# Crossing counts behind a turning that goes gather by gather, one crossing table in the last step, last heads copied in chunks

### What is the reference?

```python
# attention: B, H, S, D = 2, 8, 768, 64
for t in range(S):
    state = gamma * state + outer(k[:, :, t], v[:, :, t])
    y[:, :, t] = scale * (q[:, :, t] @ state)
x = y as 1536 rows of 512

# layer 1: E = 8 experts, F = 1024; rows with x @ w_skip > 0 only
e = argmax(x @ w_gate1);  x += gate[e] * (relu(x @ w1[e]) @ w2[e])

# layer 2: every row; each expert takes its first `capacity` rows, the rest give 0
e = argmax(x @ w_gate2);  pos = number of earlier rows with the same e
out = gate[e] * (relu(x @ w1[e]) @ w2[e]) if pos < capacity else 0
```

### What does the change do?

- `first_in` becomes two semaphores, one for each of the two gathers. `turn_first` turns all four blocks of the first gather's rows, then waits for the second gather and turns its four.
- The crossing counts leave the end of layer 1 and stand behind `turn_first`, in place of two dummy matmuls (`keep_clock`, which issues full-size matmuls of zeros). A new semaphore `crossed` holds DVE before `find_fits`.
- Of the two crossing tables, the one for the last expert but one is built where both were, in the first job of layer 1, and the other at the start of the last step of layer 1.
- `choose_late` copies the logits out and computes `below` after the choice instead of before and within it.
- ACT copies the last attention step's heads in three chunks, and TensorE waits for each chunk.

```diff
--- before.py
+++ after.py
@@ -287,7 +287,8 @@
         y_half = sem("y_half")
         first_mapped = sem("first_mapped")
         first_ids = sem("first_ids")
-        first_in = sem("first_in")
+        first_in = [sem(f"first_in{t}") for t in range(2)]
+        crossed = sem("crossed")
         first_half = sem("first_half")
         late_placed = sem("late_placed")
         x_half_done = sem("x_half_done")
@@ -494,7 +495,8 @@
                         job = Job(layer, base, 0, t, a)
                         job.e = 2 * (t % (E // 2)) + a
                         if first and a == 1:
-                            hold(sp, first_in, n_win * 32)
+                            for t in range(2):
+                                hold(sp, first_in[t], n_win * 16)
                         for c in range(4):

                             sp.wait_ge(chunk_used[c], job.all + 1)
@@ -594,7 +596,7 @@
                         nc.gpsimd.indirect_dma_start(
                             out=xg[:, 0, t], out_offset=None, in_=x,
                             in_offset=bass.IndirectOffsetOnAxis(ap=first_id[:, t:t + 1], axis=0),
-                            bounds_check=N, oob_is_err=False).then_inc(first_in, 16)
+                            bounds_check=N, oob_is_err=False).then_inc(first_in[t], 16)

                 ahead = 4 // tb

@@ -657,10 +659,12 @@
                     for a in range(2):
                         hold(pool, yo_free[i][a], (w * (E // 2) + E // 2 + 1) * 16 * tb)
                     if i == 0:
-                        hold(pool, first_in, w * 32 + 32)
+                        for t in range(2):
+                            hold(pool, first_in[t], w * 16 + 16)
                         hold(pool, early_in, w * 16 + 32)
                     else:
-                        hold(pool, first_in, (n_first + w + 1) * 32)
+                        for t in range(2):
+                            hold(pool, first_in[t], (n_first + w + 1) * 16)
                     pool.sem_inc(window_stored[i], 1)
                 n_win = win.count()
                 base = n_win * (E // 2)
@@ -689,7 +693,11 @@

             def copy_o(n):
                 act.wait_ge(o_done, n + 1)
-                nc.scalar.copy(o_t[:, n % 2, :], ps_o[:, 0:HC * P]).then_inc(o_copied, 1)
+                if n < STEPS - 1:
+                    nc.scalar.copy(o_t[:, n % 2, :], ps_o[:, 0:HC * P]).then_inc(o_copied, 1)
+                else:
+                    for c in range(HC):
+                        nc.scalar.copy(o_t[:, n % 2, c * P:(c + 1) * P], ps_o[:, c * P:(c + 1) * P]).then_inc(o_copied, 1)

             def copy_rows(n):
                 b, half, hp, k = n // (2 * HP), n % (2 * HP) // HP, n % HP, n // HP
@@ -1030,15 +1038,15 @@
             def choose_late(j, chain):

                 lg, at = ps_t[:, DM:DM + E], G + j
-                nc.vector.tensor_copy(next_lg[:, j], lg).then_inc(fin_stored, 1)
                 chain.step(nc.vector.tensor_reduce(top[:, at:at + 1], lg, AX_X, ALU.max))
-                chain.put(nc.vector.tensor_scalar(below[:, at], lg, top[:, at:at + 1], None, ALU.subtract))
                 chain.step(nc.vector.scalar_tensor_tensor(out=hot[:, at], in0=lg, scalar=top[:, at:at + 1], in1=const("expert"),
                                                           op0=ALU.is_equal, op1=ALU.mult))
                 chain.step(nc.vector.tensor_reduce(tmp2[:, at:at + 1], hot[:, at], AX_X, ALU.min))
                 nc.vector.scalar_tensor_tensor(out=hot1[:, at], in0=const("expert"), scalar=tmp2[:, at:at + 1],
                                                in1=valid[:, j:j + 1].broadcast_to([P, E]),
                                                op0=ALU.is_equal, op1=ALU.mult).then_inc(hot_ready[1], 1)
+                nc.vector.tensor_copy(next_lg[:, j], lg).then_inc(fin_stored, 1)
+                chain.put(nc.vector.tensor_scalar(below[:, at], lg, top[:, at:at + 1], None, ALU.subtract))

             def rank_late(j, chain):

@@ -1130,6 +1138,10 @@
                                                               op0=ALU.mult, op1=ALU.add)
                         last.then_inc(y_half if cols.stop < DM else y_read[0], 1)

+                def cross(j):
+
+                    return nc.vector.tensor_tensor(above[:, j], repeat(iota_b[:, 0:P], 1, G), repeat(offset[:, j], 2, P), ALU.is_gt)
+
                 def next_logits(job, experts):

                     dve.wait_ge(y_read[0], job.n + 2)
@@ -1154,6 +1166,7 @@
                         next_logits(this, range(E // 2, E))
                         return
                     if i == 0:
+                        cross(1).then_inc(above_ready, 1)
                         add_y(this)
                         split(nxt, 2)
                         dve.wait_ge(lg2_in, w * 16 + 16)
@@ -1251,12 +1264,11 @@
                         relu(first, 1)
                         wchain.step(nc.vector.tensor_scalar(rank[:], rank[:], -float(cap), None, ALU.add))
                         place(0, range(G)).then_inc(slots_ready[0], 1)
-                        for j in range(LATE):
-                            last = nc.vector.tensor_tensor(above[:, j], repeat(iota_b[:, 0:P], 1, G), repeat(offset[:, j], 2, P), ALU.is_gt)
-                        last.then_inc(above_ready, 1)
+                        cross(0)
                     else:
                         copy_half(first)
                         split_x(first)
+                        hold(dve, crossed, w + 1)
                         find_fits(wchain)
                         split(first, 1)
                         relu(first, 0)
@@ -1364,6 +1376,7 @@
                 if n == STEPS - 1:
                     pe.wait_ge(update_read, STEPS)
                     for c in range(HC):
+                        pe.wait_ge(o_copied, STEPS + c)
                         last = pe.matmul(ps_u[:, c * NL:(c + 1) * NL], o_t[:, n % 2, c * P:(c + 1) * P], iw[:, n % HP, P:],
                                          start=True, stop=True)
                     last.then_inc(parts_ready, 1)
@@ -1466,13 +1479,13 @@
                     last.then_inc(turned[i], 1)

                 def turn_first(job):
-                    hold(pe, first_in, (n_first + w) * 32)
-                    for kk in range(KD):
-                        for t in range(tb):
+                    for t in range(tb):
+                        hold(pe, first_in[t], (n_first + w) * 16)
+                        for kk in range(KD):
                             last = pe.matmul(ps_t[:, kk * cap + t * P:kk * cap + (t + 1) * P], job.rows_of(t)[:, kk * P:(kk + 1) * P], ident,
                                              start=False, stop=True, is_transpose=True, skip_group_check=True)
-                        if kk == 1:
-                            last.then_inc(first_half, 1)
+                            if t == 1 and kk == 1:
+                                last.then_inc(first_half, 1)
                     last.then_inc(turned[1], 1)

                 def half_of(kk):
@@ -1629,7 +1642,8 @@
                     first = Job(layer, base, w, 0, 0)
                     if i == 1:
                         turn_first(first)
-                        keep_clock(ps_h[:, 0, :], 2)
+                        hold(pe, ids_ready[1], w + 1)
+                        cross_counts().then_inc(crossed, 1)
                     hidden(first, 0, first=i == 1)
                     if i == 0:
                         pe.wait_ge(gates_carried[0], w + 1)
@@ -1664,9 +1678,8 @@
                             pe.matmul(ps_t[:, kk * 2 * P:(kk + 1) * 2 * P], yo[:, 1, kk * P:(kk + 1) * P], late_hot[:],
                                       start=kk % 2 == 0, stop=False, skip_group_check=True)
                         pe.wait_ge(slots_ready[1], w * 3 + 3)
-                        map_next([G + 1])
+                        map_next([G + 1]).then_inc(slots_mapped[1], 1)
                         pe.wait_ge(above_ready, w + 1)
-                        cross_counts().then_inc(slots_mapped[1], 1)
                     else:
                         output_by_block(last_two[1])
                         for kk in range(0, KD, 2):
```

### What does the profiler show before the change?

One profiled execution on the slowest core, in us unless ns is written; L12 is line 12 of the kernel. 1 busy time (PEld: TensorE's weight loads), 2 busy tenths in 40 slices (PEclk: granted clock), 3 DMA queues, 4 the chain that ended last, 5 costly groups with the idle time before them and its releaser, 6 DMA issues.

```text
span 387.8 us, 7686 instructions
## 1 busy us (share of the span) xinstructions
PE 376.2 (97%) x2868; PEld 338.6 (87%) x2868; DVE 263.6 (68%) x479; ACT 170.4 (44%) x216; POOL 89.0 (23%) x89
## 2 busy tenths in 40 slices
PE   8999999899999999999799999999999999999996
PEld 6788887798889988998698998989989898898983
DVE  3876878799989888978597658463564736448340
ACT  2444453434433553350555455455543744545510
POOL 5010000262443323230623030403104040130203
PEclk9999999999999999999999999999999999999999
DMA  8999999799999999629397999766748666530102
GB/s 274 367 379 383 363 390 385 230 348 353 355 352 365 350 376 328 231 50 388 102 334 250 334 390 371 241 211 229 254 141 294 207 198 228 174 147 0 54 0 90
DMA packets 56178, 101.97 MB, mean 263 GB/s; under 512 B 6750, under 2 KB 18526, under 8 KB 56016
## 3 DMA queue, kind: packets, MB, share of 16 engines
q1 hardware_dynamic: 46048, 85.67, 63.0%
q0 software_dynamic: 4736, 12.13, 9.5%
q10 hardware_dynamic: 5360, 3.70, 3.0%
HBM read 90.44 MB, written 12.73 MB: 266 GB/s over the span
## 4 chain that ended last, share of the span: by engine, by line
PE 89%; DMA 3%; issue 2%; DVE 2%; SPq 1%; ACT 1%; POOL 0%; ACTq 0%; POOLq 0%; DVEq 0%
PE ps_h L1528 37%; PE ps_y L1556 31%; PE ps_o L1353 3%; PE ps_s L1318 3%; PE ps_r L1372 3%; PE ps_y L1572 3%; PE ps_u L1332 3%; PE ps_t L1464 2%; PE ps_o L1345 2%; DMA xg<-x_rows,first_id 1%; DMA k_in<-in_k_rows 1%; PE ps_t L1488 1%; DVE above L1255 0%; SPq L442 0%; SPq L430 0%
## 5 line engine op out<-in xcount | busy, mean ns | idle before, releaser
L1098 DVE TENSOR_TENSOR w_lo<-raw,w_hi 128x2048 fp32r<-128x2048 f32 x48 | 109.3, 2289 | 19.6 <-ACT w_hi L764 19.1
L764 ACT CAST w_hi<-raw 128x2048 fp32r<-128x2048 f32 x48 | 90.5, 1905 | 3.5 <-PE ps_y L1556 3.3
L1116 DVE SCALAR_TENSOR_TENSOR h_lo<-ps_h,h_hi 128x512 fp32r<-128x512 f32 x48 | 33.1, 689 | 57.8 <-ACT h_hi L781 57.6
L1556 PE MATMUL ps_y<-w_hi,h_hi 128*128 128x512 f32 x176 | 70.7, 402 | 0.5 <-DVE h_lo L1116 0.5
L781 ACT ACTIVATE h_hi<-ps_h 128x512 fp32r<-128x512 f32 x48 | 28.7, 598 | 92.3 <-PE ps_h L1528 92.3
L1556 PE MATMUL ps_y<-w_hi,h_lo 128*128 128x512 f32 x176 | 68.7, 391 | 0.0
L1556 PE MATMUL ps_y<-w_lo,h_hi 128*128 128x512 f32 x176 | 68.7, 390 | 0.0
L1528 PE MATMUL ps_h<-x_f,raw 128*128 128x128 f32 x512 | 59.2, 275 | 0.4 <-DVE x_f L1109 0.4
L1528 PEld LDWEIGHTS ps_h<-x_f,raw 128*128 128x128 f32 x512 | 58.5, 192 | 1.1 <-issue 0.5
L553 POOL DMA_INDIRECT xg<-x_rows,slot_in x14 | 16.5, 1177 | 114.8 <-ACT yo L792 105.3
L1528 PE MATMUL ps_h<-x_hi,w_hi 128*128 128x256 f32 x256 | 41.1, 283 | 0.2 <-issue 0.2
(11 more groups left out here) (198 smaller groups left out, 427.7 us busy)
## 6 DMA issues: line engine op xcount, KB each, us to landing
raw<-in_moe_w SPq DMA_DIRECT2D x64, 1024.0 KB, 7.3
q_t<-in_q_cols SPq DMA_DIRECT2D x16, 192.0 KB, 4.9
k_t<-in_k_cols SPq DMA_DIRECT2D x16, 192.0 KB, 6.2
k_in<-in_k_rows SPq DMA_DIRECT2D x15, 192.0 KB, 6.2
v_in<-in_v_rows SPq DMA_DIRECT2D x15, 192.0 KB, 6.3
out<-zero SPq DMA_DIRECT2D x1, 2816.0 KB, 10.7
w_wide<-w_next SPq DMA_DIRECT2D x1, 2048.0 KB, 8.4
x_rows<-rows ACTq DMA_DIRECT2D x4, 384.0 KB, 7.4
```

What stands on the lines that cost most here:

```text
L764: nc.scalar.copy(w_hi[c], raw[:, 4 * job.par + c, :]).then_inc(hi_done[c], 1)
L1098: nc.vector.tensor_tensor(w_lo[c], raw[:, 4 * job.par + c, :], w_hi[c].bitcast(F32), ALU.subtract).then_inc(lo_done[c], 1)
L1116: nc.vector.scalar_tensor_tensor(out=h_lo[:, cols], in0=ps_h[:, g % 2, :], scalar=0.0, in1=h_hi[:, cols].bitcast(F32), op0=ALU.max, op1=AL ...
L1556: last = pe.matmul(ps_y[:, t, :], ht, wt, start=(fb == 0 and z == 0), stop=(fb == 2 * QB - 1 and z == 2))
```

### What were the times without the change?

| what | value |
| --- | --- |
| time, median of 3 runs | 390.13 us (389.1 to 390.81) |
| profiled execution, its own time | 389.74 us |
| its span | 387.8 us, 7686 instructions |
| mean granted TensorE clock | 0.998 |
| TensorE matmuls (PE) busy | 376.2 us, 97% |
| VectorE (DVE) busy | 263.6 us, 68% |
| ScalarE (ACT) busy | 170.4 us, 44% |
| GpSimd (POOL) busy | 89.0 us, 23% |

### Did it help?

New time over old: 0.9964, so close to no change.

| what | before | after |
| --- | --- | --- |
| time, median of 20 runs each | 389.16 us (388.33 to 390.97) | 387.89 us (387.02 to 389.26) |
| ratio after to before | | 0.9964, 95% interval 0.9952 to 0.9976 |
| profiled execution, its own time | 389.74 us | 387.91 us |
| its span, instructions | 387.8 us, 7686 | 385.7 us, 7685 |
| mean granted TensorE clock | 0.998 | 0.999 |

The three runs ahead of the prediction had put the kernel before at 390.13 us; with 17 more it stands at 389.16 us. The change gave 0.36% (0.24 to 0.48%), 1.4 us of 389.16; between the two medians it is 1.27 us.

The account below looks back on a forecast made before the run. TensorE's chain of waits was taken as the bound in all three places touched. Savings of 0.2 + 0.48 + 0.5 = 1.2 us took 390.1 to 389.0 us, range 387.9 to 390.3.

Parts of the forecast that it names:

- The base: Whole kernel: the time before the change was taken as 390.1 us, from which 1.2 us was subtracted.
- its three terms: Savings forecast at the end of attention, layer 1's first expert and layer 2's start: 0.2 + 0.48 + 0.5 = 1.2 us.
- End of attention: Last heads' copy in three chunks lets PE start on the first; of a 0.26 us wait, 0.2 us goes.
- First expert: Layer 1: one crossing table fewer moves DVE about 1.7 us ahead, so PE's 0.48 us wait for h_lo goes.
- It costs nothing: Second crossing table, 1.7 us, lands before an operation where DVE idles 2.30 us for PE, so adds no time.
- Start of layer 2: First gather turned while the second flies; four transposes instead of eight behind the last landing, half of 1.07 us: 0.5 us.
- The counts fit beside VectorE's copy: Layer 2 start: crossing counts, 0.74 us, fit beside DVE's x_hi copy, 0.69 us, replacing the dummy matmuls.
- inside PE's wait for the gather: Before layer 2's turning: the 24 crossing matmuls, 0.74 us, cost nothing in their old place; moving them saves nothing.
- The strongest way to slower: Layer 2 start: clock at half level, 4 us cost against 1.2 saved, 392.9 us; chance of over 0.5% slower 0.05.

### Why the change gained what was forecast, and why the time still fell below the range

**What made the kernel faster.** TensorE, busy for 376 us in either kernel, stood still less in three places. The largest is the first expert of layer 1, where the two crossing tables had kept VectorE from making h_lo in time: from the expert's hidden matmuls to its output went 7.78 us before and 7.06 after, 0.72 us. At the start of layer 2 the time from the landing of the second gather to the first hidden matmul fell from 2.22 to 1.78 us, 0.44 us, since half of the transposes are done while the second gather flies. The last attention heads, copied in chunks, gave 0.15 us. That makes 1.31 us, against 389.16 to 387.89 us measured, 1.27 us between the medians (0.36%, interval 0.24 to 0.48%, which is 0.9 to 1.9 us). Adding a third table to the kernel before lengthened the stretch of that expert by 1.66 us, for one more comparison of 1.76 us on VectorE, which shows that the tables bound it; the whole of layer 2's new start put into the kernel before alone showed the shorter distance again (1.78 us). The split between the parts rests on the traces: alone, moving the table measured 0.999 (0.9976 to 1.0004) and the new start of layer 2 0.9994 (0.9973 to 1.0016), neither told from nothing. The chunks were not tried alone, but from the last ps_o matmuls to the logits went 2.18 us in four profiles of four with them and 2.33 to 2.34 in six of six without.

**The base, the step that failed.** The prediction took 1.2 us off 390.13 us, the median of three runs, and wrote 389.0 us, range 387.9 to 390.3. The change was sized well (1.2 forecast, 1.27 measured), but the kernel before is at 389.16 us over 20 runs, 1.0 us below its start value, and the time came out at 387.89 us. Three runs that spread over 1.7 us (389.1 to 390.81) can't fix a base to a few tenths of a microsecond. Executions of the kernel before come in two groups, 388.8 us at a mean granted clock of 0.998 or more and 390.0 us at 0.996 or less (48 and 15 executions); how many of each three runs catch decides their median. The time fell below the range by 0.01 us. Its lower end lay 1.1 us under the forecast; the base used up 1.0 us of that, and the rest was too little for an error in the change. That the change itself came out so close is in part luck: its three terms missed by -0.05, +0.24 and -0.06 us, and the runs alone fix it only to 0.9 to 1.9 us.

**End of attention: right, a little over.** "I take 0.2 us", out of a wait of 0.26: it was 0.15, as three copies take 0.60 us and one 0.48.

**First expert: right mechanism, too small.** The prediction took the 0.48 us that the row showed as idle before the output matmuls. The stretch shrank by 0.72 us, 0.24 more, because TensorE's matmuls overlap by about this much when nothing holds them up: in the kernel after, 64 hidden matmuls with 7.30 us of busy time fill only 7.06 us up to the next one. The Trainium skill, page "Perfetto Trace Analysis", section "Per-instruction lifecycle: what the profiler-reported window actually captures", says that TensorE's end times are estimated by the profiler and not observed; the trace agrees, as far as ends that lie behind the next start can show it.

**"It costs nothing" for the second table: partly false.** The room was there: VectorE's idle time fell from 2.30 to 0.63 us and its next operation started on time. What the prediction left out is the neighbour. GpSimd's scatter of the logits, issued beside the table, took 1.66 us instead of 0.97; so it did in all four kernels that build the table there, and in none of the six that don't. In the kernel with the table three steps earlier, the scatter beside the table's new place took the 1.66 us. VectorE then waits for the logits behind it. In the whole change that wait was 0.21 us and reached nothing; with the table moved alone it was 1.01 us, and TensorE's counts started 0.5 us late, which took away most of the 0.72. The table is no special case. The scatter beside it ended 0.85 us behind it, and in the profile of the kernel before 13 indirect DMAs issued beside VectorE's splitting of weights, which has two inputs in SBUF like the table, took 1.7 to 2.6 us and ended 0.84 to 0.92 us behind it, while ten beside h_lo, with one input in PSUM, took 0.97 to 1.02. The Trainium skill, page "SBUF — State Buffer", section "SBUF: two separate sides", says that VectorE and GpSimd share a pair of ports as an exclusive lock, and that a VectorE operation with two inputs in SBUF holds it for its whole length against a GpSimd operation that reads SBUF. The trace agrees as to which operations are held up and until when; that the port is the reason was not tried.

**Start of layer 2: right, slightly over.** Half of eight transposes was put at 0.5 us and gave 0.44. The counts fit beside VectorE's copy, as said. That they lie inside PE's wait for the gather where they were, and cost nothing there, held too: in all five profiles with the counts in front they ended 0.1 to 1.9 us before the second gather landed, though it landed anywhere from 4.0 to 5.8 us after its issue. Only once the turning is split do they stand in the way a little. With the split turning but the counts left in front, the first four transposes ran where TensorE would have stood waiting (0.33 us lay between the counts and the landing), and from the landing to the hidden matmuls went 1.84 us: 0.38 us less than the 2.22 before, and 0.06 more than with the counts behind. The time of that kernel, 388.73 us (ratio 1.0001, interval 0.9986 to 1.0016), is too coarse to show either.

**The strongest way to slower: it happens, but not by the change as far as the runs tell.** The prediction feared the granted clock at its half level at the start of layer 2, for 4 us and at a price of 4 us, 392.9 us in all. A second set of runs of the same change measured only 0.9997 of before (0.9977 to 1.0017), and its profile shows the mechanism: TensorE busy 1.50 of 3.00 us ahead of layer 2, then a granted clock of 0.53 for 3 us, and the first eight hidden matmuls in 2.05 us instead of 1.19. The four executions of that set with a low mean clock took 389.5 us, the two others 387.85, so the fall cost 1.65 us. One execution, with the second table earlier, reached 392.24 us, at 0.50 to 0.55 over some 7 us. Four of the six executions of the second set had a low mean clock, five of the 20 of the first set, and 15 of 63 of the kernel before. The Trainium skill, page "TensorE: Matmul & The Clock Gate", section "What's actually happening", ties the clock to how busy TensorE has been; here the fall did follow an emptier stretch in both profiles that show one, but the kernel before, with 0.96 busy of 3.00 us, kept 1.00. Taking the two dummy matmuls out of the kernel before left the share of such executions at three in twelve, and filling the idle stretch of the whole change with two such matmuls left two in twelve (387.89 us, ratio 0.9969, interval 0.9952 to 0.9985). So far as these runs tell, it is a cost that falls on every kernel here by chance; shares of two to four in six or twelve can't exclude that the change shifts them. It is also open whether dummy matmuls shorten it: in the kernel before without them the three low-clock executions took 391.9 us at a mean clock of 0.991, while the 15 with them took 390.0 at 0.993 to 0.996. That points to a longer fall without them, but three are few and none of the three was profiled. At like clock the change gains 1.1 us, 388.8 to 387.7.

### What carries over to other kernels?

Size a wait from start to start across the stretch (7.78 against 7.06 us here), not by the idle time shown before the waiting instruction (0.48), which leaves out the overlap of pipelined matmuls. Where an engine waits for a DMA, count from the landing: with the turning split and nothing else changed, the transposes in one piece took their old time and seemed to gain nothing, though the first four had run across the landing, which was worth 0.38 us. Before work is put into an engine's idle time, look at what the other engines do beside it, above all a DMA that GpSimd issues while VectorE reads two inputs from SBUF: 1.76 us of VectorE in a gap of 2.30 lengthened a scatter by 0.69 us. And with a change of 0.3%, fix the base first: list executions by their granted clock, compare like with like, and let the range hold the spread of the base (1.7 us over three runs) and not only that of the change.

### What did the runs show of the hardware?

- The same gather of 128 rows landed 3.9 to 6.1 us after its issue in the profiles of this kernel and its variants, with like work around it.
- The granted clock fell to its lower level for 3 to 7 us in two profiles of this kernel's kind at the same spot and not in the eight others; over all executions a mean clock of 0.996 or less went with 0.9 to 2.9 us more.
- A comparison on VectorE of 128x1536 bf16 out of two operands in SBUF, 1.76 us long, lengthened GpSimd's indirect DMA that began 0.95 us after it from 0.97 to 1.66 us. In the profile of the kernel before, 13 indirect DMAs issued beside an fp32 subtraction with two operands in SBUF ended 0.84 to 0.92 us behind it, whether they were issued early or late in it (one issued 0.03 us after its start was not held up), and ten beside an operation with one operand in PSUM took 0.97 to 1.02 us.
